# Attention into two MLPs: row maxima and sums turned on VectorE in squares of 32 and spread by DMA, with the division behind the first MLP

**Profiler page.** How to read it: one execution, slowest core, us unless ns; L and a number is a source line. 1 busy time by engine, 2 the same in 40 slices (tenths; PEclk the granted TensorE clock), 3 DMA queues, 4 the chain that set the end, 5 groups by cost and what they waited for, 6 DMA issues and landing times.

```text
span 1407.1 us, 19487 instructions
## 1 busy us (share of the span) xinstructions
PE 1365.1 (97%) x6000; PEld 1094.6 (78%) x6000; DVE 1088.8 (77%) x1689; ACT 823.9 (59%) x1417; POOL 444.9 (32%) x295
## 2 busy tenths in 40 slices
PE   4599999999999999999999999999999999999998
PEld 3477887887887878878878788788787787887776
DVE  6868878778678787787786887877968877778775
ACT  2465665656656656656566566565665665655644
POOL 2740522413405314234054142241440522413400
PEclk8699999999999999999999999999999999999999
DMA  7100000000000000000000000000000000000000
GB/s 255 68 1 16 0 15 15 0 15 7 7 15 7 7 15 0 15 7 7 15 7 7 15 0 15 15 0 15 7 7 15 0 15 15 0 15 0 8 8 8
DMA packets 9514, 23.26 MB, mean 17 GB/s; under 512 B 1184, under 2 KB 1312, under 8 KB 8992
## 3 DMA queue, kind: packets, MB, share of 16 engines
q1 hardware_dynamic: 6048, 16.85, 3.6%
q10 hardware_dynamic: 3456, 6.29, 1.2%
HBM read 16.85 MB, written 6.29 MB: 16 GB/s over the span
## 4 chain that ended last, share of the span: by engine, by line
PE 90%; DVE 6%; ACT 1%; DMA 1%; issue 0%; SPq 0%; DVEq 0%; ACTq 0%
PE ps_y L639 14%; PE ps_y L641 13%; PE ps_y L640 13%; PE ps_h L641 12%; PE ps_h L639 12%; PE ps_h L640 12%; PE ps_s L639 4%; PE ps_s L640 4%; PE ps_s L641 4%; DVE g_lo L545 3%; PE ps_t L670 2%; PE ps_t L682 2%; DMA kv_raw<-kvT 1%; ACT g_full L372 1%; DVE g_hi L543 1%; DVE wide L502 0%
## 5 line engine op out<-in xcount | busy, mean ns | idle before, releaser
L283 POOL TENSOR_TENSOR s_sb<-s_sb,max_sb 128x512 f32<-128x512 f32 x138 | 205.3, 1523 | 577.6 <-ACT max_sb L349 577.6
L537 DVE SCALAR_TENSOR_TENSOR g_lo<-ps_h,g_hi 128x512 fp32r<-128x512 f32 x384 | 264.0, 688 | 153.1 <-ACT g_hi L367 150.5
L372 ACT ACTIVATE g_full<-ps_h 128x512 f32<-128x512 f32 x384 | 229.8, 598 | 252.6 <-PE ps_h L641 247.6
L545 DVE TENSOR_TENSOR g_lo<-g_full,g_hi 128x512 fp32r<-128x512 f32 x384 | 309.6, 806 | 13.1
L639 PE MATMUL ps_y<-g_hi,down_hi 128*128 128x512 f32 x768 | 313.4, 408 | 1.6 <-DVE g_lo L545 0.5
L641 PE MATMUL ps_y<-g_hi,down_lo 128*128 128x512 f32 x768 | 303.4, 395 | 0.0
L640 PE MATMUL ps_y<-g_lo,down_hi 128*128 128x512 f32 x768 | 302.4, 394 | 0.0
L367 ACT ACTIVATE g_hi<-ps_h 128x512 fp32r<-128x512 f32 x384 | 229.1, 597 | 94.2 <-PE ps_h L641 81.7
L543 DVE CAST g_hi<-g_full 128x512 fp32r<-128x512 f32 x384 | 161.9, 422 | 28.1 <-ACT g_full L372 28.0
L639 PEld LDWEIGHTS ps_y<-g_hi,down_hi 128*128 128x128 f32 x768 | 144.7, 188 | 47.7 <-DVE g_lo L545 18.6
L515 DVE TENSOR_TENSOR a_lo<-s_sb,a_hi 128x512 fp32r<-128x512 f32 x144 | 171.3, 1190 | 1.2 <-ACT a_hi L362 1.2
(11 more groups left out here) (90 smaller groups left out, 1774.9 us busy)
## 6 DMA issues: line engine op xcount, KB each, us to landing
kv_raw<-kvT SPq DMA_DIRECT2D x12, 512.0 KB, 5.4
q_raw<-qT SPq DMA_DIRECT2D x24, 256.0 KB, 2.6
outT<-out_sb ACTq DMA_DIRECT2D x24, 256.0 KB, 2.0
w_raw<-w_in SPq DMA_DIRECT2D x2, 1024.0 KB, 6.2
w_raw<-w_out SPq DMA_DIRECT2D x2, 1024.0 KB, 7.3
wsr_sb<-w_sr SPq DMA_DIRECT2D x1, 64.0 KB, 3.2
alpha_sb<-alpha SPq DMA_DIRECT2D x1, 8.0 KB, 3.5
```

What stands on the lines that cost most here:

```text
L283: nc.gpsimd.tensor_tensor(s_sb[:, c, :], s_sb[:, c, :], max_sb[:], ALU.subtract).then_inc(diff_done, 1)
L372: nc.scalar.activation(g_full[:, f % RING, :], ps_h[:, f % RING, :], ACT.Gelu_apprx_sigmoid).then_inc(act_done, 1)
L537: nc.vector.scalar_tensor_tensor(g_lo[:, f % RING, :], ps_h[:, f % RING, :], 0.0, f32(g_hi[:, f % RING, :]), ALU.max, ALU.subtract).then_i ...
L545: nc.vector.tensor_tensor(g_lo[:, f % RING, :], g_full[:, f % RING, :], f32(g_hi[:, f % RING, :]), ALU.subtract).then_inc(g_split, 1)
```

**Starting point.**

| | before |
|---|---|
| measured time, median of 3 | 1409.32 us |
| span of the profiled execution | 1407.1 us |
| TensorE matmul, busy | 1365.1 us (97%) |
| VectorE, busy | 1088.8 us (77%) |
| ScalarE, busy | 823.9 us (59%) |
| GpSimd, busy | 444.9 us (32%) |
| share of TensorE in the chain that ended last | 90% |

**Task.**

```python
# q (1, 12288, 128), kv (1, 384, 32, 128), d_ff = 2048, float32
kv_pool = kv.reshape(B, H // 4, 4, W // 4, 4, C).mean(axis=(2, 4))
k = v = kv_pool.reshape(B, -1, C) @ w_sr               # 768 keys
s = (q @ k.transpose(0, 2, 1)) / np.sqrt(C)
a = np.exp(s - s.max(-1, keepdims=True))
a /= a.sum(-1, keepdims=True) + 1e-09
x = a @ v
h = x @ w_in1
y = (np.maximum(h, 0.0) + alpha * np.minimum(h, 0.0)) @ w_out1
h = y @ w_in2
out = (h * (1.0 / (1.0 + np.exp(-1.702 * h)))) @ w_out2
```

**Modification.** The sixteen TensorE turns of each tile are gone. `over_squares` on VectorE turns a 128x512 tile in squares of 32x32, reduces along the free axis, brings the four groups of 32 partitions beside one another with three copies and reduces again; a last 32x32 turn makes rows, which one DMA stores to DRAM and a second one spreads over 128 partitions. The sums' inverse is multiplied onto the first MLP's output. (ReLU, `mix` and the products are linear in a positive factor per token.) During tile t, the exponentials and attended values of tile t + 1 are made in the first MLP, and the scores of tile t + 2 in the second. Eight of sixteen casts of the second MLP go to ScalarE. The two MLPs get an accumulator each. The setup takes w_in1 transposed from the host, works on the scores of tiles 0 and 1, and works on weights in pieces of 512; the second MLP's weights are split in tile 0.

```diff
-    SCORES_AT = {LAG: (1,), LAG + 1: (2, 3)} | {LAG - 2 + c: (c,) for c in range(4, KC)}
-    TURN_MAX_AT = max(SCORES_AT) + 2
...
+    EXP_AT = {7: 0, 9: 1, 10: 2, 12: 3, 13: 4, 15: 5}
+    LO_AT = {8: 0, 10: 1, 11: 2, 13: 3, 14: 4}
+    ATTEND_AT = {11: 0, 13: 1, 14: 2}
+    QUERIES_AT = 6
+    SCORES_AT = {2: 0, 4: 1, 5: 2, 7: 3, 8: 4, 10: 5}
+    ATTENDED_AT = 4
+    SUMS_AT = 6
+    MAX_AT = 11
+    FIRST_SUMS_AT = 9
+    W2_HI_AT = {3: 0, 4: 1, 5: 2, 6: 3, 8: 4, 10: 5, 12: 6, 14: 7}
+    CAST_ON_ACT = (1, 3, 5, 7, 9, 11, 13, 15)
...
         @block.sync
+            def spread_max(b):
+                sp.wait_ge(row_max_made, b + 1)
+                sp.dma_start(max_row, row_max[0:STRIPS, :]).then_inc(max_stored, DMA)
+                if not first(b):
+                    sp.wait_ge(diff_done, b * KC)
+                sp.wait_ge(max_stored, b * DMA + DMA)
+                row = max_row.rearrange("c j -> (c j)").rearrange("(o n) -> o n", o=1)
+                sp.dma_start(max_sb[:], row.broadcast_to([P, TOK])).then_inc(max_in, DMA)
...
+            with sp.Fori(0, TILES - 3) as t:
+                load_queries(t + 3)
+                spread_inverse(t + 1)
+                spread_max(t + 1)
+                store(t)
...
         @block.scalar
             def gelu(t, f):
...
+                if f in CAST_ON_ACT:
+                    act.wait_ge(act_done, t * UPS + (CH + f + 1))
+                    nc.scalar.copy(g_hi[:, f % RING, :], g_full[:, f % RING, :]).then_inc(act_cast, 1)
...
         @block.vector
+            def over_squares(src, parts, op, steps, before):
+                nc.vector.transpose(squares, src[:]).then_inc(steps, 1)
+                dve.wait_ge(steps, before + 1)
+                nc.vector.tensor_reduce(parts[:, 0:STRIPS], squares.rearrange("p (c j) -> p c j", j=SQ), AX.X,
+                                        op).then_inc(steps, 1)
+                dve.wait_ge(steps, before + 2)
+                for g in range(1, GROUPS):
+                    nc.vector.tensor_copy(parts[0:SQ, g * STRIPS:(g + 1) * STRIPS],
+                                          parts[g * SQ:(g + 1) * SQ, 0:STRIPS]).then_inc(steps, 1)
+                dve.wait_ge(steps, before + GROUPS + 1)
...
+            def inverse_sums(u):
+                before = u * STEPS
+                dve.wait_ge(exp_sum_done, u * (KC - 1) + (KC - 1))
+                over_squares(exp_sum, parts_sum, ALU.add, sum_steps, before)
+                nc.vector.tensor_reduce(denom[:], parts_sum[0:SQ, :].rearrange("p (g c) -> p c g", g=GROUPS), AX.X,
+                                        ALU.add).then_inc(sum_steps, 1)
+                dve.wait_ge(sum_steps, before + STEPS)
+                nc.vector.tensor_scalar(denom[:], denom[:], EPS, None, ALU.add).then_inc(denom_done, 1)
+                dve.wait_ge(denom_done, u + 1)
+                nc.vector.reciprocal(lines_inv[:, 0:STRIPS], denom[:]).then_inc(inv_done, 1)
+                dve.wait_ge(inv_done, u + 1)
+                if not first(u):
+                    dve.wait_ge(inv_stored, u * DMA)
+                nc.vector.transpose(row_inv[:], lines_inv[:]).then_inc(row_inv_made, 1)
...
+            def divide(t):
+                dve.wait_ge(y_complete, t * 2 + 1)
+                dve.wait_ge(inv_in, t * DMA + DMA)
+                nc.vector.tensor_tensor(y_full[:], ps_y1[:], inv_sb[:], ALU.mult).then_inc(y_made, 1)
+                dve.wait_ge(y_made, t + 1)
+                nc.vector.tensor_copy(y_hi[:], y_full[:]).then_inc(y_hi_made, 1)
+                dve.wait_ge(y_hi_made, t + 1)
+                nc.vector.tensor_tensor(y_lo[:], y_full[:], f32(y_hi[:]), ALU.subtract).then_inc(y_split, 1)
+
+            def tile(t, attend, score):
                 for f in range(LAG, CH):
                     relu_lo(t, f)
+                    if score and f == QUERIES_AT:
+                        queries_hi(t + 1)
+                    if first(t) and f == FIRST_SUMS_AT:
+                        inverse_sums(0)
+                    if attend and f in LO_AT:
+                        weights_lo(t + 1, LO_AT[f])
+                for c in range(len(LO_AT), KC if attend else 0):
+                    weights_lo(t + 1, c)
+
+                divide(t)
                 for f in range(CH):
                     gelu_parts(t, f)
+                    if attend and f == ATTENDED_AT:
+                        attended_lo(t + 1)
+                    if attend and f == SUMS_AT:
+                        inverse_sums(t + 1)
+                    if score and SCORES_AT.get(f, 0) >= 1:
+                        chunk_max(t + 1, SCORES_AT[f])
+                    if score and f == MAX_AT:
+                        token_max(t + 1)
...
         @block.tensor
+            def tile(t, attend_next, score):
                 for f in range(LAG, CH):
                     up(t, 0, f)
                     down(t, 0, f - LAG)
+                    if attend_next and f in ATTEND_AT:
                         attend(t + 1, ATTEND_AT[f])
+                passes(ps_y1[:], mix_hi[:], mix_lo[:], x_hi[:], x_lo[:], False, False)
                 for f in range(CH - LAG, CH):
                     down(t, 0, f)
+                for c in range(len(ATTEND_AT), KC if attend_next else 0):
+                    attend(t + 1, c)
+
                 for f in range(CH):
                     up(t, 1, f)
+                    if score and f in SCORES_AT:
+                        scores(t + 1, SCORES_AT[f])
                     if f >= LAG:
                         down(t, 1, f - LAG)
                 for f in range(LAG):
+                    if attend_next:
                         up(t + 1, 0, f)
                     down(t, 1, CH - LAG + f)
```

More of the change, by code:

```diff
@@ L197, in attention_mlp_kernel @@
         act_done = sem("act_done")
-        gelu_hi_made = sem("gelu_hi_made")
+        act_cast = sem("act_cast")
+        dve_cast = sem("dve_cast")
         g_split = sem("g_split")
         y_complete = sem("y_complete")
+        y_made = sem("y_made")
         y_hi_made = sem("y_hi_made")
         y_split = sem("y_split")
+        w_in = [sem(f"w_in{i}") for i in range(5)]
+        kv_in = [sem(f"kv_in{i}") for i in range(KV_RING)]
         def f32(ap):
@@ L208, in cols, with piece, first_score_bank, next_score_bank @@
             return slice(b * P, (b + 1) * P)
+        def piece(i):
+            return slice(i * PIECE, (i + 1) * PIECE)
         def first(t):
             return isinstance(t, int) and t == 0
[L213 to L220, removed]
+        def first_score_bank(c):
+            return (ps_s, ps_x)[c % 2][:]
+        def next_score_bank(b, c):
+            return (ps_y1, ps_y2)[c % 2][:] if first(b) else ps_s[:]
+        def scores_of(u, c):
+            return s0(c) if first(u) else s_sb[:, c, :]
+        STEPS = 2 + (GROUPS - 1) + 1
+        mix_ps = ps_y1[:, 0:C]
+        CASTS_ACT = len(CAST_ON_ACT)
+        CASTS_DVE = CH - CASTS_ACT
+        def casts_before(f, on_act):
+            return sum((j in CAST_ON_ACT) == on_act for j in range(f))
         block = ctx.enter_context(nc.Block())
@@ L305, in _ @@
             sum_exponentials(0)
[L306 to L324, removed]
+            subtract_max(0)
+            second_lo(0)
+            queries_lo(2)
+            second_lo(1)
+            sum_exponentials(1)
+            with pool.Fori(1, TILES - 2) as t:
+                subtract_max(t)
+                queries_lo(t + 2)
+                sum_exponentials(t + 1)
+            subtract_max(TILES - 2)
             sum_exponentials(TILES - 1)
@@ L385, in tile, with second_hi @@
-            def tile(t, last):
-                if not last:
-                    scores_to_sbuf(t + 1, 0)
+                nc.scalar.copy(x_hi[:], ps_x[:]).then_inc(x_hi_made, 1)
+            def second_hi(i):
+                m, j = divmod(i, PIECES)
+                act.wait_ge(w_in[3 + m], DMA)
+                nc.scalar.copy((up_hi, down_hi)[m][1][:, piece(j)],
+                               w_raw2[:, i * PIECE:(i + 1) * PIECE]).then_inc(w2_hi, 1)
+            def tile(t, attend, score):
@@ L388, in tile @@
                 for f in range(LAG, CH):
-                    if not last and f in EXP_AT:
-                        exponentials(t + 1, EXP_AT[f])
                     relu_hi(t, f)
-                    if last:
-                        continue
-                    for c in SCORES_AT.get(f, ()):
-                        scores_to_sbuf(t + 1, c)
-                    if f == SPREAD_MAX_AT:
-                        max_to_sbuf(t + 1)
-                    if f in EXP_AT:
-                        exponentials_hi(t + 1, EXP_AT[f])
@@ L400, in tile @@
-                if not last:
-                    for c in range(len(EXP_AT), KC - 1):
-                        exponentials(t + 1, c)
-                        exponentials_hi(t + 1, c)
-                    exponentials(t + 1, KC - 1)
-                act.wait_ge(y_complete, t * 2 + 1)
```

(211 more changed lines are left out.)

361 lines of the change are left out of this document (203 added, 158 removed).

**Predicted.** The prediction took TensorE to bound the loop, busy for 519.57 of 520 us in the middle. Its terms summed as 1409 - 40 - 4 - 9 + 7 + 2 = 1365 us, range 1350 to 1384.

**After the run.** The kernel now needs 3.7% less time.

The changed kernel takes 1357.45 us (median of four, 1355.91 to 1358.96) against 1409.45 us (the kernel before again, median of four): ratio 0.9634, interval 0.962 to 0.9647.

The account below looks back on a forecast made before the run.

Parts of the forecast that it names:

- TensorE's time in the loop: In the loop, sixteen turns leave each of 23 tiles, four groups at 0.44 us each: 40 us less.
- the waits: Between the two MLPs and in the second, VectorE's bursts and the division cost 0.2 to 0.4 us per tile: 7 us more.
- the setup: Before the first MLP, the division leaves; its first matmul starts at about 62 us instead of 71.45: 9 us less.
- the 4 us for tile 1's scores: The 18 matmuls for tile 1's scores move from the loop into the setup: 4 us off the loop.
- The way to a slower time that the prediction named: In the loop, VectorE bursts and late exponentials cost TensorE over 2.3 us per tile: about 1415 us; chance of slower 0.04.
- The first and last tile: Waits of 2 to 3 us in the first and last tile, entered in the sum as 2 us more.

**Why the prediction was right, and where its terms were off.**

**The main cause is TensorE's time in the loop, and it was forecast.** The step was: TensorE is full, so sixteen turns per tile, four groups at 0.44 us, are 40 us. Measured over 23 tile periods of the two traces: 39.2 us less, with 360 turns and three attend matmuls fewer (a period in the middle fell from 55.83 to 54.13 us). With sixteen idle turns per tile put back into the changed kernel it took 1395.91 us instead of 1357.45, 38.5 us more, with TensorE busy for 520.00 of 520 us in both. That is three quarters of the gain of 52 us. The other terms were off by more than the 7.5 us by which the sum missed: the waits (7 us) and the setup (3.8 us) came out better than forecast, and most of the 4 us for tile 1's scores never came, so that a part of the closeness is luck.

**Waits between tiles, +7 us forecast: none came.** The step was that VectorE's bursts and the division between the MLPs would cost 0.2 to 0.4 us a tile. TensorE idled for 0.00 of 1120 us. The division, the cast and the low part took 0.69 + 0.43 + 0.69 us in the loop, beside 2.1 us of attend matmuls, and TensorE's first matmul behind them needs only the high part. The bursts are covered for two reasons. The sum gave a number to neither; a run on the changed kernel showed the first, runs on the kernel before the second:

- Eight of sixteen casts moved to ScalarE. With them back on VectorE the changed kernel took 1374.09 us, 16.6 us more, and TensorE waited 17.3 us for low parts behind the burst of the maxima. The way to a slower time that the prediction named, bursts on VectorE that cost TensorE over 2.3 us a tile, thus has a real mechanism with a third of that price, 0.7 us a tile, and this part of the change is what keeps it out. (By the prediction's own sum 2.3 us a tile give 1411 us; the 1415 us that it named need 2.5.)
- GpSimd's work moved away from the second MLP's low parts. In the kernel before, up to two low parts a tile took 1.67 us instead of 0.69 beside a GpSimd operation; in the changed kernel none of 384 takes over 0.695 us. With 12 of 16 turns left out of the kernel before and nothing else, only 15.5 us came; TensorE newly waited 0.5 us a tile for a low part that was held while GpSimd made the low part of the queries (q_lo). With q_lo left out as well 32.4 us came. So the turns are paid in full only if nothing on VectorE is late behind them. In the changed kernel's middle tiles GpSimd works in the first MLP alone (713.70 to 737.7 us, the second MLP's first cast at 742.10), beside that MLP's low parts, which read PSUM. That this new order is needed there was not tested.

**The setup, -9 us forecast, gave -12.8.** The step was that the division's chain leaves the way to the first MLP, whose first matmul would then start at about 62 us; it started at 58.69. The chain did leave, but its length was read wrongly: of its 17 us, about 11 us were not work. Three operations on VectorE, the scaling of the sums, the wide copy of their inverse and the low part of the attended values, took 3.50, 4.47 and 4.51 us; such shapes take 0.17, 0.43 and 0.69 us elsewhere in the same trace, and each ended within 0.6 us after a 4.5 us GpSimd operation on 128x2048 weights (54.88 to 59.41, 59.38 to 63.87 and 66.24 to 70.76 us). With only the second MLP's weight splits held back, the division kept where it was, the kernel before took 1402.84 us, 6.5 us less, and two of the three fell to 0.43 and 0.69 us. With the whole division of the first tile left out it took 1398.85 us, 10.5 us less. The other 2 us of the 12.8 (weights in pieces, w_in1 turned by the host, shorter mixing) were not isolated.

Timeline of the kernel before, GpSimd and then VectorE:

```profile
54.88 4.53 POOL L309 TENSOR_TENSOR down_lo<-w_raw,down_hi 128x2048 fp32r<-128x2048 f32 x1
59.38 4.49 POOL L313 TENSOR_TENSOR up_lo<-w_raw,up_hi 128x2048 fp32r<-128x2048 f32 x1
66.24 4.52 POOL L318 TENSOR_TENSOR down_lo<-w_raw,down_hi 128x2048 fp32r<-128x2048 f32 x1
55.95 3.49 DVE L523 TENSOR_SCALAR denom<-col_sum 128x4 f32<-128x4 f32 x1
59.69 4.46 DVE L502 COPY wide<-inv 128x512 f32<-128x512 f32 x1
66.80 4.50 DVE L551 TENSOR_TENSOR x_lo<-x_full,x_hi 128x512 fp32r<-128x512 f32 x1 [0.68 <-ACT x_hi L383]
```

Four numbers per partition take as long as GpSimd has left: that is a hold, not work. The Trainium skill, "SBUF — State Buffer", section "SBUF: two separate sides", says that VectorE and GpSimd share a port pair that is locked for a whole instruction, when VectorE runs in a two-port mode or reads two SBUF inputs. The trace agrees: operations with a PSUM operand, as the first MLP's low part (0.69 us on the mean of 384), were not held.

The hold also stands in the changed kernel's setup. Two low parts of 128x512 on the way to the first MLP took 3.50 us each (from 41.53 and 45.55 us; 0.68 us alone), beside GpSimd's scaling of 128x2048 weights (40.41 to 44.48 and 44.55 to 48.49 us). What moving that work would give was not run.

**The 4 us of tile 1's scores moved into the setup did not come back.** The step was that 18 matmuls leave the loop. They left tile 0's first MLP, and so did eight turns, but it is only 0.2 us shorter (three attend matmuls, 0.7 us, came in). The hold now strikes there: three copies of 32x16 numbers, 0.56 us together elsewhere, took 2.97 us beside GpSimd's pieces of the second MLP's weights, and a low part was late behind them. TensorE idled for 2.4 us, to 78.58 us. After that idle time its granted clock was 0.50 from 80 to 82 us, the level of 1.2 GHz, and nine matmuls from 80.00 to 83.65 us took 3.65 us instead of 2.1. Below, from the changed kernel's timeline:

```profile
70.68 5.51 POOL L358 TENSOR_TENSOR up_lo<-kv_raw,up_hi 128x512 fp32r<-128x512 f32 x4
73.25 2.97 DVE L564 COPY parts_sum<-parts_sum 32x16 f32<-32x16 f32 x3
76.53 0.91 DVE L587 TENSOR_SCALAR denom<-denom 32x16 f32<-32x16 f32 x1
78.58 0.50 PE L711 MATMUL ps_y<-g_hi,down_hi 128*128 128x512 f32 x1 [2.38 <-DVE g_lo L604]
```

**The first and last tile, 2 to 3 us of waits forecast, in the sum +2.** Tile 0's wait and slow matmuls are told above. In the last tile nothing covers the division, as forecast, but from the first MLP's last output to the end of the span it cost only 0.6 us more than before (27.2 and 27.8 us), since TensorE's first matmul waits for the division and the cast and no longer, as it did before, for the low part.

**What to carry to other kernels.**

Where one engine is full for the whole loop, price what leaves its queue at its rate in the chain, and then ask of the runners-up not how busy they are but how long their longest burst is against the slack of the ring: with all casts on it VectorE was 77% busy in the middle and cost TensorE 0.7 us a tile, at 73% it cost none, and in the kernel before, at 78%, it cost 0.5 us in all. Look for operations whose time is not that of their shape, and see which GpSimd operation ends with them; delaying such operations gave 6.5 us here, where leaving out the whole held chain gave 10.5.

**What the runs showed of the hardware.**

A float32 turn of 128x128 costs a full TensorE 0.105 us, against 0.23 us from one fp32r matmul over 512 columns to the next. VectorE's turn of 128x512 in squares of 32 takes 0.70 us, no more than a reduction of that shape (0.69 us), and a whole reduction over partitions 2.5 us. A DMA store of the 2 KB of maxima landed in 1.3 us and the one that spreads them over 128 partitions in 3.0 us, at the median; TensorE never waited for them in the loop.
